# Preparing linear-attention units two ahead instead of one, with the state's addition between the halves of a preparation

**Trace summary.** How to read it: one execution, slowest core, us unless ns; L and a number is a source line. 1 busy time by engine, 2 the same in 40 slices (tenths; PEclk the granted TensorE clock), 3 DMA queues, 4 the chain that set the end, 5 groups by cost and what they waited for, 6 DMA issues and landing times.

```text
span 784.0 us, 14951 instructions
## 1 busy us (share of the span) xinstructions
PE 766.3 (98%) x5089; PEld 674.0 (86%) x5090; DVE 316.5 (40%) x578; ACT 252.8 (32%) x552; POOL 250.2 (32%) x200
## 2 busy tenths in 40 slices
PE   8999989989999999999999999999999999999998
PEld 7888878878999999999999998888888888888886
DVE  7889997662222222222222224323314333143231
ACT  4665656432222222222222222212312222132130
POOL 3665655446272664535457003200102002000000
PEclk9999999999999999999999999999999999999999
DMA  8887978588474787847487012100111001100001
GB/s 294 288 282 277 300 263 285 197 292 290 161 241 162 251 280 241 280 129 273 146 277 228 30 51 78 41 28 14 41 40 40 17 23 40 40 0 13 28 0 41
DMA packets 43815, 117.68 MB, mean 150 GB/s; under 512 B 5200, under 2 KB 14032, under 8 KB 43776
## 3 DMA queue, kind: packets, MB, share of 16 engines
q1 hardware_dynamic: 19536, 57.77, 22.4%
q0 software_dynamic: 13728, 39.52, 14.8%
q10 hardware_dynamic: 10512, 19.86, 7.6%
HBM read 70.15 MB, written 17.10 MB: 111 GB/s over the span
## 4 chain that ended last, share of the span: by engine, by line
PE 93%; DMA 2%; issue 2%; DVE 1%; ACT 1%; POOL 0%; ACTq 0%; POOLq 0%; DVEq 0%
PE bank L523 60%; PE last_two L523 12%; PE bank L428 4%; PE bank L583 3%; PE bank L442 3%; PE bank L450 3%; PE bank L473 3%; PE bank L433 2%; PE bank L460 1%; PE bank L557 1%; DMA xn<-sorted_x 1%; PE bank L630 1%; DMA xd<-sorted_y,slot 0%; POOL xd L412 0%; DMA al_t<-in_alpha 0%
## 5 line engine op out<-in xcount | busy, mean ns | idle before, releaser
L523 PE MATMUL bank<-xdt,wt 128*128 128x512 f32 x648 | 151.5, 390 | 0.0
L523 PEld LDWEIGHTS bank<-xdt,wt 128*128 128x128 f32 x648 | 121.3, 188 | 25.1
L523 PE MATMUL bank<-wt,ht_r 128*128 x744 | 136.9, 338 | 0.0
L523 PE MATMUL bank<-wt,xt_r 128*128 (+1 forms) x558 | 135.2, 396 | 0.7 <-DVE xt_r L1049 0.5
L331 POOL TENSOR_TENSOR wt<-stage,wt 128x1536 fp32r<-128x1536 f32 x32 | 112.0, 3500 | 54.2 <-DMA wt<-stage 53.8
L523 PEld LDWEIGHTS bank<-wt,ht_r 128*128 128x128 f32 x744 | 128.0, 188 | 0.3 <-issue 0.2
L523 PEld LDWEIGHTS bank<-wt,xt_r 128*128 128x128 f32 x558 | 102.6, 188 | 21.3 <-issue 1.1
L983 DVE TENSOR_TENSOR ht_r<-bank,ht_r 128x512 fp32r<-128x512 f32 x62 | 39.9, 686 | 127.1 <-ACT ht_r L740 127.1
L412 POOL DMA_INDIRECT xd<-sorted_y,slot x24 | 24.8, 1034 | 198.0 <-PE bank L630 155.4
L523 PE MATMUL bank<-c_r,wp 128*128 128x512 f32 x288 | 66.9, 391 | 0.0
L851 ACT CAST c_r<-c_sb 128x512 fp32r<-128x512 f32 x48 | 29.8, 621 | 111.5 <-DVE c_sb L1124 111.5
(11 more groups left out here) (125 smaller groups left out, 965.4 us busy)
## 6 DMA issues: line engine op xcount, KB each, us to landing
wt<-stage POOLq DMA_DIRECT2D x36, 768.0 KB, 5.6
stage<-in_stream SPq DMA_DIRECT2D x32, 768.0 KB, 5.1
qk_t<-in_qk SPq DMA_DIRECT2D x24, 512.0 KB, 5.4
al_t<-in_alpha SPq DMA_DIRECT2D x24, 258.5 KB, 5.1
v_nat<-in_v SPq DMA_DIRECT2D x24, 256.0 KB, 4.2
sorted_y<-yn ACTq DMA_DIRECT2D x31, 192.0 KB, 2.3
xn<-sorted_x ACTq DMA_DIRECT2D x30, 192.0 KB, 2.4
stage<-in_stream ACTq DMA_DIRECT2D x6, 768.0 KB, 5.7
```

The source lines that it names most:

```text
L523: last = t.matmul(dst, lhsT=left(l, c), rhs=right(r, c), start=c == 0 and (l, r) == (HI, HI), stop=c == blocks - 1 and l == LO)
```

**Starting point.**

| what | value |
|---|---|
| measured time, median (range) of 3 runs | 790.93 us (790.46 to 795.41) |
| profiled execution, its time / its span | 785.73 us / 784.0 us |
| TensorE busy over the span | 98% |
| VectorE busy, of 20 us, from 80 to 100 us | 18.49 us |
| TensorE busy, of the same 20 us | 18.59 us |
| DMA engines' busy share, same stretch | 0.87 |
| a step of TensorE without a gap (72.50 to 77.54 us) | 5.04 us |
| the state's addition on VectorE (L908), mean | 350 ns |
| preparation to addition on VectorE (73.26 to 77.66 us) | 4.40 us |

**Computes.**

```python
for t in range(S):                       # 4 sequences, 8 heads, S = 768, head size 48
    state = alpha[:, :, t, :, None] * state + einsum('bhd,bhe->bhde', k[:, :, t], v[:, :, t])
    y[:, :, t] = einsum('bhd,bhde->bhe', q[:, :, t], state)
x = y.transpose(0, 2, 1, 3).reshape(3072, 384)
e_idx = argmax(x @ w_gate, axis=1)       # 8 experts, one for each token
out[mask] = gate_w * eom * (relu(x[mask] @ w1[e]) @ w2[e])     # for each expert
a, b = out @ m2_w1, out @ m2_w2
return (a * b @ w3) @ w_out
```

**Modification.** VectorE prepares units 0 and 1 first. In turn i it then does the k half of unit i+2's preparation, adds to the state of unit i, and does the q half of unit i+2; before, it prepared unit i+1 whole and then added. `khat` and `behind` get three buffers in place of two, `qhat` four in place of three, and the waits for free buffers look one unit further back. The loads, the other engines' order and the routing are not changed.

```diff
-            ... ("khat", [P, 2, NP * P], F32) ...
-            ... ("behind", [P, 2, RUN], F32), ("qhat", [P, 3, NP * P], F32) ...
+            ... ("khat", [P, 3, NP * P], F32) ...
+            ... ("behind", [P, 3, RUN], F32), ("qhat", [P, 4, NP * P], F32) ...
...
-            def prepare(i):
+            def prepare_k(i):
                 a = al_t[:, i % QD, :]
                 dve.wait_ge(alpha_in[i % QD], 16 * times(i, QD))
...
-                back = behind[:, i % 2, :]
-                wait(dve, decayed, i - 1)
+                back = behind[:, i % 3, :]
+                wait(dve, decayed, i - 2)
...
-                wait(dve, scored, i - 1)
-                wait(dve, k_nat, i - 1)
-                d.tensor_tensor(segments(khat[:, i % 2, :]), qk_t[:, i % QD, 1, :, :], segments(back)[:, :, 1:SEG],
+                wait(dve, scored, i - 2)
+                wait(dve, k_nat, i - 2)
+                d.tensor_tensor(segments(khat[:, i % 3, :]), qk_t[:, i % QD, 1, :, :], segments(back)[:, :, 1:SEG],
                                 ALU.mult).then_inc(k_scaled, 1)
+
+            def prepare_q(i):
+                a = al_t[:, i % QD, :]
                 dve.wait_ge(inverted, i + 1)
...
-                wait(dve, scored, i - 2)
-                wait(dve, y_made, i - 2)
-                d.tensor_tensor(segments(qhat[:, i % 3, :]), ...
+                wait(dve, scored, i - 3)
+                wait(dve, y_made, i - 3)
+                d.tensor_tensor(segments(qhat[:, i % 4, :]), ...
...
-            prepare(0)
+            for i in range(2):
+                prepare_k(i)
+                prepare_q(i)
             for i in range(U):
-                if i + 1 < U:
-                    prepare(i + 1)
+                if i + 2 < U:
+                    prepare_k(i + 2)
                 update(i)
+                if i + 2 < U:
+                    prepare_q(i + 2)
```

More of the change, by code:

```diff
@@ L111, in build @@
             nc.sbuf_usable_end,
-            ("qk_t", [P, QD, 2, NP, P], F32), ("khat", [P, 2, NP * P], F32), ("before", [P, RUN], F32),
-            ("al_t", [P, QD, RUN + 1], F32), ("behind", [P, 2, RUN], F32), ("qhat", [P, 3, NP * P], F32), ("khn", [P, NP * P], F32),
+            ("qk_t", [P, QD, 2, NP, P], F32), ("khat", [P, 3, NP * P], F32), ("before", [P, RUN], F32),
+            ("al_t", [P, QD, RUN + 1], F32), ("behind", [P, 3, RUN], F32), ("qhat", [P, 4, NP * P], F32), ("khn", [P, NP * P], F32),
             ("att", [P, 2, 2, NP, P], F32), ("state", [P, B, NP, D], F32), ("carried", [P, 3, NP, D], F32),
@@ L427, in scores @@
                         half = slice(r * HALF, (r + 1) * HALF)
-                        last = t.matmul(ps_s[r][:, p * P:(p + 1) * P], lhsT=khat[half, i % 2, p * P:(p + 1) * P],
-                                        rhs=qhat[half, i % 3, p * P:(p + 1) * P], start=True, stop=True)
+                        last = t.matmul(ps_s[r][:, p * P:(p + 1) * P], lhsT=khat[half, i % 3, p * P:(p + 1) * P],
+                                        rhs=qhat[half, i % 4, p * P:(p + 1) * P], start=True, stop=True)
                 last.then_inc(scored, 1)
@@ L432, in scores @@
                 for p in range(NP):
-                    last = t.transpose(ps_n[:, p * P:(p + 1) * P], khat[:, i % 2, p * P:(p + 1) * P], ident[:])
+                    last = t.transpose(ps_n[:, p * P:(p + 1) * P], khat[:, i % 3, p * P:(p + 1) * P], ident[:])
                 last.then_inc(k_nat, 1)
@@ L450, in add_carried @@
                         last = t.matmul(ps_y[r * HALF:r * HALF + D, p * P:(p + 1) * P], lhsT=carried[half, i % 3, p, :],
-                                        rhs=qhat[half, i % 3, p * P:(p + 1) * P], start=False, stop=True,
+                                        rhs=qhat[half, i % 4, p * P:(p + 1) * P], start=False, stop=True,
                                         skip_group_check=True)
@@ L698, in carry_state @@
                     last = s.activation(carried[:, i % 3, p, :], state[:, i % B, p, :], ACT.Copy,
-                                        scale=behind[:, i % 2, p * SEG:p * SEG + 1])
+                                        scale=behind[:, i % 3, p * SEG:p * SEG + 1])
                 last.then_inc(decayed, 1)
@@ L899, in prepare @@
                 dve.wait_ge(before_made, i + 1)
-                wait(dve, scored, i - 2)
-                wait(dve, y_made, i - 2)
-                d.tensor_tensor(segments(qhat[:, i % 3, :]), qk_t[:, i % QD, 0, :, :], segments(before[:, :])[:, :, 1:SEG],
+                wait(dve, scored, i - 3)
+                wait(dve, y_made, i - 3)
+                d.tensor_tensor(segments(qhat[:, i % 4, :]), qk_t[:, i % QD, 0, :, :], segments(before[:, :])[:, :, 1:SEG],
                                 ALU.mult).then_inc(q_scaled, 1)
```

**Outcome.** Run time went up by 3.4%.

The changed kernel takes 819.44 us in the median (816.44 to 820.18, 4 runs) against 790.88 us before (790.46 to 795.41, now 4 runs). The ratio, estimated from the single runs and not from the two medians, is 1.034, with a 95% interval of 1.031 to 1.037. The forecast was 794 us with a range that ended at 801. The profiled execution's own time is 819.79 us, its span 818.1 us; the profiled execution before was one of the quickest of its kernel, so the two spans differ by 34.1 us, the medians by 28.6 us.

What follows compares the result with a forecast made beforehand. The prediction took VectorE and TensorE as nearly balanced in the first 140 us. About 6 us of new waits for the addition, against part of 7.7 us removed, made gaps some 3 us larger: 794 us, range 787 to 801.

Steps and rivals of the forecast that it cites:

- readier operands: Ahead of TensorE's scores: operands prepared sooner could give back at most all its gaps there, 7.7 us.
- the addition behind the k half: On VectorE: the state's addition ends 3.1 us into the next step; TensorE's attention product wants it at 2.56 us.
- alpha's median for each unit: VectorE's k half: alpha taken to land 5.1 us after issue, some 5.5 us after the scores began.
- So the wait moves from the scores to this point: At TensorE's attention product: waiting for the addition costs about 0.25 us a step, 6 us over 24 units.
- The same sum: For the addition: alpha some 5.5 us after the scores began, k half 2.27, addition 0.35, done at 8.1 us.

**Why the prediction was wrong.**

**The cause.** The kernel became 28.6 us slower (790.9 to 819.4 us) because the change, though it edits no line of the routing, moved two pieces of VectorE's in-order work behind the preparation of a further unit, and TensorE needs both in its very next step: the token counts went behind a whole preparation, the state's addition behind its k half. That preparation starts only when its alpha has landed, so VectorE's wait for alpha (6.7 us before, 34.7 us after) now stood in front of them. TensorE waited 19.7 us ahead of the rank products that use the counts and 9.5 us for the addition, and behind some of these waits ran part of the attention at half its clock (11.6 us more for the same products). What the change meant to remove, the wait ahead of the scores, it did remove: 7.7 to 0.4 us.

**What shows it.** In the kernel before, with nothing else changed, putting the routing one preparation later gave 819.6 us, the whole loss, with a wait of 5.4 us for the counts in the first step with ranks, where the changed kernel has 5.6 us. That the totals are equal is partly luck: that kernel pays nothing for the addition, but keeps 6.3 us of waits ahead of the scores and waits another 6.5 us for the token slots that the late routing makes from the ranks. In the changed kernel, with the counts put ahead of the k half and the addition (and the ranks' own operations ahead of the q half), the time fell to 798.9 us, and no wait for the counts was left; the remaining 1.1% came with 15.0 us of waits for the addition (9.2 + 5.8). With alpha and k loaded one unit earlier and the order left alone it fell to 801.4 us; with early loads and the routing between the addition and the q half, to 787.6 us, 0.4% below the kernel before. The order thus costs something by itself: with alpha and k early in both kernels, the new order takes 801.4 us and the old one 783.5, 17.9 us apart, against 28.6 us with the loads as they were. The late loads cost 6.6 us in the old order and 18.1 us in the new one. Each makes the other dearer, so 20.5 us (the counts) and 18.1 us (the loads) can't be added.

**Point by point.**

- Right: the waits ahead of the scores were the most that readier operands could give back, 7.7 us as the forecast read them (8.7 us with two small ones put down to other causes), and they nearly all went: 0.5 us is left.
- Right: alpha's loads don't move with the preparations, since they queue behind a v that waits for an old output (v issued at 66.05 us, just after the scores at 65.94, and alpha at 66.47). Alpha landed 5.0 us after its issue in the median, as before, and VectorE's wait for it grew fivefold.
- Right in kind, too small: the addition behind the k half makes TensorE wait. The forecast was about 6 us in all; the trace has 9.5 us, and 15.0 us where the counts were out of the way. It took alpha's median for each unit, but the long waits come from the late ones: there are five waits of up to 3.3 us, and none in most steps; ahead of one of 2.99 us, alpha was issued at 66.47 and VectorE's wait for it ended at 74.11, 7.6 us later.
- The step that failed: "So the wait moves from the scores to this point", the attention product that needs the addition. It followed the addition only. In its place the runs show the counts as the larger wait, 19.7 us against 9.5. The routing was counted as load on VectorE, not as a thing that TensorE waits for. The same sum, made for the counts, would have shown it: before, they end 1.5 us after the addition begins (66.73 to 68.20), some 1.2 us ahead of the product that wants them (69.38); the q half, 1.9 us by its two operations (1.21 + 0.69), uses up more than those 1.2 us, and the k half and alpha come on top.
- Not foreseen: the cost of an idle TensorE beyond the idle time. After a wait of 5.64 us for the counts the 16 attention products took 1.98 us in place of 1.09. The granted clock had fallen while TensorE was idle: it was 0.50 from 52.00 to 54.87 us, the lower of the engine's two levels (1.2 GHz against 2.4), stayed there for the rest of the step, and was 1.00 again in the step after the next. No run kept the waits and the clock apart; the 11.6 us are read from the trace.

The Trainium skill, page "TensorE: Matmul & The Clock Gate", section "What's actually happening", says that a clock gate sets the engine's rate by how busy it has lately been, at half or full. This trace agrees: at a granted clock of 0.50 the 16 products took 1.98 us, at 1.00 they took 1.09 us.

```profile
52.00:54.87 2.87, 0.00 (x0) 0.03 (x1) 2.52 (x8) 0.00 (x0) 0.29 (x1) 0.50 0.84 275
54.87:60.44 5.57, 5.57 (x52) 5.02 (x52) 3.81 (x7) 0.00 (x0) 0.00 (x0) 0.50 0.01 3
65.94:70.98 5.04, 5.04 (x79) 4.57 (x77) 2.97 (x4) 3.54 (x10) 3.66 (x5) 1.00 0.73 268
```

These are three stretches of the changed kernel by windows: length, busy us and instructions of TensorE, its weight loads, VectorE, ScalarE and GpSimd, then the granted clock, the DMA share and GB/s. The first is the end of the wait for the counts, the second the rest of that step, and the third a full step at full clock.

**What to carry to other kernels.**

Write an engine's in-order stream of before and after side by side, and for each operation that moved back ask who waits for it and how soon, the small side work above all: here some 1.2 us of counting in a few units was the larger part, and putting it ahead again, with the rest of the routing, won back 20.5 of the 28.6 us. Working further ahead without moving the loads brings the early work's wait for data to the front of the queue, before everything that is due now. No run here shows a gain from working two units ahead: with early loads it took 787.6 us at best, and one unit ahead with the same loads 783.5. Where such waits show, first try the order of the loads: alone, in the kernel before, it gave 0.8%.

**What the runs showed of the hardware that was not expected.**

Idle stretches of TensorE came with slower products behind them, about half as much again: 21.0 us more idle time came with 11.6 us more busy time for the same products. Not each wait did so, and its length alone did not decide: behind a wait of 2.99 us for the addition (76.59 us) the 16 attention products took 1.09 us as usual, at a granted clock of 1.00. With the counts put ahead of the k half, they took 1.98 us at 0.50 behind a wait of 2.56 us, and 1.09 us at 1.00 behind one of 2.59 us.
